# Rounding the second expert's weights on the chip instead of fetching them a second time

## The diff under test

The second expert's `w_hi` is no longer fetched. ScalarE rounds its eight raw pieces into `w_hi`: one piece after each of the hidden tiles 4 to 7 of the first expert's second part, two more after them, ahead of the next expert's row tiles, and two behind those tiles. VectorE subtracts pieces 0 to 3, one each behind its hidden tiles 5, 6 and 7, and one more after the last; POOL subtracts pieces 4 to 7. The counts of `hi_in` fall by one transfer for all later experts and the dense layer.

```diff
--- before.py
+++ after.py
@@ -548,7 +548,7 @@
 
             def split_piece(p, slot, k):
                 pool.wait_ge(raw_in[k], 16 * p)
-                pool.wait_ge(hi_in[k], 16 * p)
+                pool.wait_ge(hi_in[k], 16 * p - 16)
                 pool.tensor_tensor(piece(w_lo, slot, k), piece(w_raw, slot, k), piece(w_hi, slot, k).bitcast(F32), ALU.subtract).then_inc(pieces_split, 1)
 
             def load_weights(p, e, slot, source):
@@ -642,9 +642,12 @@
             pool.wait_ge(tables_ready, 1)
             e = pool.value_load(t_ord[0:1, 1:2], min_val=0, max_val=E - 1)
             pool.wait_ge(head.xb_in[1], 16)
-            load_weights(1, e, 1, w_source)
-            pool.wait_ge(pieces_split, PIECES)
-            split_weights(1, 1)
+            for k in range(PIECES):
+                load_raw(e, 1, w_source, k)
+            pool.wait_ge(pieces_split, PIECES + KD)
+            for k in range(KD, PIECES):
+                pool.wait_ge(early_hi, PIECES + k + 1)
+                pool.tensor_tensor(piece(w_lo, 1, k), piece(w_raw, 1, k), piece(w_hi, 1, k).bitcast(F32), ALU.subtract).then_inc(pieces_split, 1)
             with pool.Fori(1, LONG // 2 + 1) as i:
                 for slot in range(2):
                     p = pool.snap(2 * i + slot)
@@ -779,6 +782,10 @@
                 for t, m in enumerate(row_tiles(HEADS[p])):
                     x_split(head, turns_before(p) + t, x_hi, t, m)
 
+            def round_second(k):
+                act.wait_ge(raw_in[k], 16)
+                act.activation(piece(w_hi, 1, k), piece(w_raw, 1, k), ACT.Copy).then_inc(early_hi, 1)
+
             def first_head():
                 for t, m in enumerate(row_tiles(PART2)):
                     x_split(head, 2 + t, x_hi, t, m)
@@ -786,7 +793,13 @@
                     y_copy(head, t, t, P)
                 for i in range(KF):
                     up_split(head, KF + i, PART2, i)
+                    if i >= KD:
+                        round_second(i - KD)
+                round_second(4)
+                round_second(5)
                 turned_head(1)
+                round_second(6)
+                round_second(7)
                 for t, m in enumerate(row_tiles(PART2)):
                     y_copy(head, 2 + t, 2 + t, m)
 
@@ -1415,11 +1428,18 @@
                 for i in range(KF):
                     up_split(over, KF * b + (i - KF), SHORT, i)
 
+            def split_second(k):
+                dve.wait_ge(early_hi, PIECES + k + 1)
+                dve.tensor_tensor(piece(w_lo, 1, k), piece(w_raw, 1, k), piece(w_hi, 1, k).bitcast(F32), ALU.subtract).then_inc(pieces_split, 1)
+
             def second_part():
                 for t, m in enumerate(row_tiles(PART2)):
                     x_split(head, 2 + t, x_lo, x_hi, t, m)
                 for i in range(KF):
                     up_split(head, KF + i, PART2, i)
+                    if i > KD:
+                        split_second(i - KD - 1)
+                split_second(3)
                 turned_head(1)
 
             second_part()
@@ -1459,7 +1479,7 @@
             def split_ffn(slot, k):
                 if slot == 0:
                     dve.wait_ge(raw_first[k], 32)
-                    dve.wait_ge(hi_in[k], 16 * E)
+                    dve.wait_ge(hi_in[k], 16 * (E - 1))
                 else:
                     dve.wait_ge(raw_last[k // 2], 32)
                     dve.wait_ge(hi_last[k // 2], 32)
```

## What the kernel has to compute

```python
def _moe_ref(x, w_gate, w_noise, noise, w1, w2):       # N, D, E, F = 1536, 512, 8, 1024
    noisy_logits = x @ w_gate + np.log1p(np.exp(x @ w_noise)) * noise
    top2 = np.argpartition(-noisy_logits, 2, axis=1)[:, :2]
    ...
    for e in range(E):
        for k in range(2):
            mask = top2[:, k] == e
            h = np.maximum(x[mask] @ w1[e], 0.0)
            out[mask] += top2_w[mask, k, None] * (h @ w2[e])
    return out

def reference(q, k, v, moe_..., moe2_...):
    x = attention(q, k, v).transpose(0, 2, 1, 3).reshape(1536, 512)
    x = _moe_ref(x, ...)
    h = np.maximum(x @ w_in, 0.0)
    return (s * (h * h) + b) @ w_out
```

## The kernel as it stood

| | us |
|---|---|
| median of 3 runs | 687.7 |
| lowest, highest | 684.88, 688.75 |
| span of the profiled execution | 688.1 |
| TensorE matmul busy (PE) | 672.8 (98%) |
| VectorE busy (DVE) | 263.5 (38%) |
| ScalarE busy (ACT) | 213.3 (31%) |
| GpSimd busy (POOL) | 307.6 (45%) |

### Its profile

How to read it: one execution, slowest core, us unless ns; L and a number is a source line. 1 busy time by engine, 2 the same in 40 slices (tenths; PEclk the granted TensorE clock), 3 DMA queues, 4 the chain that set the end, 5 groups by cost and what they waited for, 6 DMA issues and landing times.

```text
span 688.1 us, 10450 instructions
## 1 busy us (share of the span) xinstructions
PE 672.8 (98%) x4048; PEld 557.1 (81%) x4050; DVE 263.5 (38%) x574; ACT 213.3 (31%) x498; POOL 307.6 (45%) x278
## 2 busy tenths in 40 slices
PE   7999989999999999999999999999999999999998
PEld 3575778888788888888998888888888888888886
DVE  6676776241321214221121155843515235052230
ACT  3775863221221212122121213321324113151231
POOL 1635525768998385888899545102040020200000
PEclk9999989999999999999999999999999999999999
DMA  8998323799989393985969597902020020100001
GB/s 241 283 274 277 125 104 159 268 397 362 364 301 348 127 393 138 332 290 176 402 238 397 196 409 262 383 3 61 1 99 24 1 62 0 62 0 1 1 0 62
DMA packets 53129, 131.15 MB, mean 191 GB/s; under 512 B 6950, under 2 KB 8230, under 8 KB 53078
## 3 DMA queue, kind: packets, MB, share of 16 engines
q0 software_dynamic: 28080, 82.62, 33.8%
q1 hardware_dynamic: 24998, 47.83, 21.3%
HBM read 104.23 MB, written 25.41 MB: 188 GB/s over the span
## 4 chain that ended last, share of the span: by engine, by line
PE 90%; DMA 4%; SPq 2%; issue 1%; POOL 1%; ACT 1%; DVE 0%; ACTq 0%
PE ps L382 27%; PE ps L383 27%; PE ps L384 27%; DMA wg<-in_w_gate_dram 2%; PE ps L1694 2%; PE ps L1628 1%; PE ps L1553 1%; PE ps L1645 1%; SPq L345 1%; DMA xb<-x_sorted 1%; PE ps L1603 1%; POOL x_sorted L585 1%; DMA x_sorted<-x_sb,pos_i 1%; PE ps L1911 1%; PE ps L1548 1%
## 5 line engine op out<-in xcount | busy, mean ns | idle before, releaser
L552 POOL TENSOR_TENSOR w_lo<-w_raw,w_hi 128x1024 fp32r<-128x1024 f32 x56 | 134.4, 2415 | 20.1 <-DMA w_hi<-in_w_pieces_dram 18.4
L1051 DVE SCALAR_TENSOR_TENSOR h_lo<-ps,h_hi 128x192 fp32r<-128x192 f32 (+7 forms) x64 | 35.1, 548 | 192.7 <-ACT h_hi L745 192.7
L382 PE MATMUL ps<-w_hi,h_hi 128*128 128x512 f32 (+2 forms) x216 | 86.8, 402 | 0.0
L382 PE MATMUL ps<-x_hi,w_hi 128*128 128x192 f32 (+7 forms) x256 | 85.8, 335 | 0.0
L384 PE MATMUL ps<-x_hi,w_lo 128*128 128x192 f32 (+7 forms) x256 | 85.7, 335 | 0.0
L383 PE MATMUL ps<-x_lo,w_hi 128*128 128x192 f32 (+7 forms) x256 | 85.6, 334 | 0.0
L745 ACT ACTIVATE h_hi<-ps 128x192 fp32r<-128x192 f32 (+7 forms) x64 | 31.0, 484 | 175.5 <-PE ps L384 175.5
L384 PE MATMUL ps<-w_hi,h_lo 128*128 128x512 f32 (+2 forms) x216 | 84.7, 392 | 0.0
L383 PE MATMUL ps<-w_lo,h_hi 128*128 128x512 f32 (+2 forms) x216 | 84.6, 392 | 0.0
L1475 DVE SCALAR_TENSOR_TENSOR sqr<-relu,sbb 128x512 f32<-128x512 f32 x48 | 36.2, 754 | 113.0 <-ACT relu L916 112.2
L383 PE MATMUL ps<-y_lo,w_hi 128*128 128x512 f32 (+1 forms) x200 | 76.1, 381 | 0.0
(11 more groups left out here) (235 smaller groups left out, 1115.9 us busy)
## 6 DMA issues: line engine op xcount, KB each, us to landing
w_raw<-in_w_pieces_dram POOLq DMA_DIRECT2D x56, 512.0 KB, 14.4
w_hi<-in_w_pieces_dram POOLq DMA_DIRECT2D x56, 512.0 KB, 15.2
x_sorted<-zrow SPq DMA_DIRECT2D x7, 896.0 KB, 14.4
xb<-x_sorted SPq DMA_DIRECT2D x22, 256.0 KB, 7.1
y_sorted<-ysb SPq DMA_DIRECT2D x22, 256.0 KB, 2.0
w_raw<-in_w_pieces_dram SPq DMA_DIRECT2D x8, 512.0 KB, 6.4
w_hi<-in_w_in_dram POOLq DMA_DIRECT2D x8, 512.0 KB, 7.2
w_raw<-in_w_in_dram SPq DMA_DIRECT2D x8, 512.0 KB, 8.4
```

The source lines that it names most:

```text
L382: pe.matmul(acc, l_hi, r_hi, start=start, stop=False, skip_group_check=True)
L552: pool.tensor_tensor(piece(w_lo, slot, k), piece(w_raw, slot, k), piece(w_hi, slot, k).bitcast(F32), ALU.subtract).then_inc(pieces_split, 1)
L1051: dve.scalar_tensor_tensor(out=lo[:, at, i % FT, 0:rows], in0=ps[:, i % FT, 0:rows], scalar=0.0, in1=hi[:, at, i % FT, 0:rows].bitcast(F32 ...
```

## Forecast, written ahead of the run

The prediction took TensorE to bound the kernel. It added a 2.8 us stop to 687.7 us, giving 690.5, less perhaps 0.2 us for lighter DMA traffic: 690.3 us, range 687.0 to 692.8.

## Measured

New time over old: 1.0052, so slower.

The changed kernel takes 692.3 us (median of 14 runs, 689.0 to 695.6), the kernel before 687.8 us beside it (14 runs). The ratio is 1.0052, with a 95% interval of 1.0034 to 1.0070: 3.6 us slower. The forecast was 690.3 us, within a range of 687.0 to 692.8.

A forecast was written before the change was run, and what follows sets the result against it.

The forecast's parts named there:

- dropping 4 MB of transfers and four of POOL's subtractions brings nothing: DMA queues and POOL: the work taken off them is not on the path, so it was given no gain.
- the first roundings and subtractions hide between the hidden tiles: ScalarE, first expert's second part: the first three roundings fall behind hidden tiles over 1.3 us apart and hardly delay them.
- Where TensorE would stop, and for what: TensorE's second group of transposes: waits for x_lo, late because three roundings delay x_hi by about 3.0 us.
- The stop was put at 2.8 us: TensorE's transposes, due about 143.4 us, wait about 2.8 us for x_lo, ending about 146.3; the end moves as much.
- The 0.2 us for lighter traffic: Whole kernel: lighter DMA traffic might give back perhaps 0.2 us, taking 690.5 to 690.3 us.
- The chances: Whole time: faster by over 0.5% 0.05, within 0.5% 0.58, slower by over 0.5% 0.37; expected cost 0.4%.
- VectorE's subtractions end before `x_hi` is there: VectorE ahead of the next expert's row tiles: its subtractions end near 144.4 us, before x_hi is there.

## Review

### Why the prediction was right: ScalarE's queue in front of the row tiles, and a clock that fell behind the stop

The change made the kernel 3.6 us slower (ratio 1.0052, interval 1.0034 to 1.0070), because three roundings of weights stand in ScalarE's order ahead of the next expert's row tiles. ScalarE rounds these into `x_hi`, VectorE makes `x_lo` from that, and TensorE may transpose the third tile only when `x_lo` of the first is ready. TensorE, which bounds the kernel, therefore stops for 2.30 us, and then works at half its clock for 3.4 us, which costs another 1.5 us. With three needless roundings at the same place in the kernel before, and nothing else changed, the kernel was 0.64% slower with the same stop of 2.31 us; with the changed kernel's work moved to other gaps of ScalarE and VectorE the ratio was 0.9990 (0.9965 to 1.0014).

The forecast of 690.3 us had the place and the cause of the stop right. That its size came near was in part luck: the stop was put too long, and a term of 1.5 us was not in the sum at all. "Stretch" below is the distance from ScalarE's work on the last hidden tile (the last block of the first expert's product up) ahead of those row tiles to its work on the third expert's first one, 53.65 us in the kernel before and 57.19 in the changed one.

- **That dropping 4 MB of transfers and four of POOL's subtractions brings nothing** was right. TensorE never waited for weights there. The version with the same savings and no stop is not measurably faster than the kernel before.
- **That the first roundings and subtractions hide between the hidden tiles** was right: the hidden tiles still come 1.34 us apart in the changed kernel (132.11, 133.45 us), as in the kernel before.
- **Where TensorE would stop, and for what** was right: at the second group of transposes, for `x_lo`, which waits for `x_hi`, which waits for three roundings. It is `x_lo` of the first row tile that TensorE waited for, ahead of the third, and not that of the second ahead of the fourth, from which the forecast reckoned.
- **The stop was put at 2.8 us and measured 2.30.** I took each rounding as 1.0 us and forgot how they overlap: three in a row take 2.94 us, start 0.1 us inside the tile before and end 0.1 us inside `x_hi`, and they use up the 0.11 us that ScalarE stood idle there before, so `x_hi` came 2.63 us late. Another 0.3 us were slack: in the kernel before `x_lo` of the first row tile was done at about 142.7 us, and the transpose that needs it began at 142.98. (The forecast's own times, 146.3 and 143.4, give 2.9 and not 2.8.)
- **The price of the clock was left out of the sum.** It is the term that was missing: 1.5 us. With the stop filled by products of zeros, the clock stayed at 1.00 and the stretch was 1.46 us shorter, with the transposes as late as before. The sum in the measured terms is 2.30 + 1.5 - 0.3 = 3.5 us (of the 0.3, about 0.2 come back later, as the next point says), where I had 2.8 - 0.2 = 2.6; the two errors partly cancel, and the size came out a quarter too small.
- **The 0.2 us for lighter traffic** are not shown as such. About as much does come back: the changed kernel is 3.73 us late at the second expert's first hidden tile and 3.54 at the third's, as the second expert's first four hidden tiles come 2.43 us apart and not 2.48. But with one or two needless roundings in the kernel before, at full traffic, they came 2.43 us apart as well, with three or six 2.48; and in the changed kernel with two roundings moved, at light traffic, 2.48. What sets this is open.
- **The chances** followed from the size: with 2.6 us expected, "within 0.5%" got 0.58 and "slower by over 0.5%" 0.37. The measured 0.52% falls just into the second, and its interval holds both. The 3.5 us of the full sum would have put the forecast on that edge.
- **That VectorE's subtractions end before `x_hi` is there** was right, but by 0.64 us only. The last of them ended just as `x_hi` began (141.93 and 141.96 us). With two of the roundings moved away, `x_lo` waited for VectorE in their place, and TensorE still stopped for 1.58 us and lost the clock: 0.42% slower. Moving a subtraction alone changed nothing (stop 2.31 us).

That the clock follows the stop is shown by the runs in which only the stop's length was changed:

| kernel | stop of TensorE | stretch longer by | clock below 1.00 |
|---|---|---|---|
| before, one needless rounding | 0.42 us | 0.19 us | no |
| before, two | 1.37 us | 1.12 us | no |
| changed, two roundings moved away | 1.58 us | 3.11 us | about 3.4 us at half |
| before, three needless roundings | 2.31 us | 3.84 us | about 3.4 us at half |
| before, six | 5.15 us | 7.78 us | about 6.8 us at half, 5.9 of them with work |
| changed, stop filled with zeros | 2.3 us, filled | 2.08 us | no |

The second row and the third differ by 0.2 us of stop and by 2.0 us of loss. Each row is one profile, the last one two; stops of 2.30 and 2.31 us were followed by the fall in all four profiles that have one unfilled. Where between 1.37 and 1.58 us the fall sets in, and whether always at the same length, is not shown. What the clock cost is somewhat under half of the time at half clock in which TensorE worked: 1.5 us beside 3.4, 2.6 beside 5.9. The page "TensorE: Matmul & The Clock Gate" of the Trainium skill, section "The HAM clock gate (the "warmup" mystery)", states that this gate has two levels only, 1.2 and 2.4 GHz; the trace agrees, with windows at 1.00, at 0.50, and between only where it changes.

### What to carry to other kernels

An engine that idles two thirds of the time can still be the wrong place for new work: what counts is what stands behind it in that engine's own order, and whether the bounding engine waits for that next. Here one microsecond of rounding behind one tile is free; behind another the first cost TensorE 0.42 us of stop, and the second and third 0.95 each. Where two engines pass a value on (`x_hi`, then `x_lo`), look for the second wait under the first before moving anything, and when TensorE would stop for some 1.5 us or more, or several times close together, count the clock behind the stop too, or keep TensorE working through it. When single executions differ by more than the effect, compare a stretch between two instructions that stand on either side of the change.

### What the runs showed of the hardware that was not expected

VectorE's small operations on SBUF stretch while POOL subtracts. In the changed kernel (start, duration, engine):

```profile
146.68 2.42 DVE L1343 TENSOR_TENSOR tb<-tb,cst 128x8 f32<-128x8 f32 x1
149.13 2.51 DVE L1344 TENSOR_TENSOR tbh<-onehot,tb 128x192 f32<-128x192 f32 x1
...
142.03 9.40 POOL L650 TENSOR_TENSOR w_lo<-w_raw,w_hi 128x1024 fp32r<-128x1024 f32 x4 [14.97 <-DVE w_lo L1433]
```

The same two took 0.16 and 0.36 us in the kernel before; there one of the operations behind them was caught (`pay<-tb,pos_f`, 1.88 us, and 0.19 in the changed kernel), and ended at 148.13 us, as one of POOL's subtractions did (145.60 + 2.49 = 148.09). In the changed kernel POOL's four subtractions are 9.40 / 4 = 2.35 us each, so they end at about 144.4, 146.7, 149.1 and 151.4 us, and the VectorE operations end at 149.10 and 151.64: each ends within about 0.2 us of the end of one of POOL's, so it seems to be let through then. The page "SBUF — State Buffer" of the Trainium skill, section "SBUF: two separate sides", describes this as a port pair that either engine holds for a whole instruction when VectorE has two inputs in SBUF and POOL reads SBUF too; the trace agrees. It cost nothing here, as VectorE was due next at 153.25 us, 1.0 us after the last of them.

The clock of TensorE fell after single stops of 1.58 us and more and not after 1.37, and a fall cost 1.5 us after stops of 1.58 and 2.31 us and 2.6 us after one of 5.15; in the shortest case that is as much as the stop itself. The fall came 0.3 to 1.4 us after the end of the stops of 1.58 to 2.31 us, and 0.9 us before the end of the one of 5.15. But 1.37 us is no safe length everywhere: in the routing of the kernel before, TensorE stopped for 0.79, 0.92 and 0.98 us within 6 us (ahead of its work at 90.74, 93.81 and 95.87 us), and the clock fell at about 94.9 us, as the last of them began:

```profile
94.00:95.00 1.00, 0.90 (x8) 0.95 0.10 27
95.00:96.00 1.00, 0.13 (x1) 0.50 0.05 20
```

And the execution's first 140 us differ by up to 10.6 us between profiles of nearly the same program, while the last 493.5 us agree within 0.1. Most of that difference is the clock as well. Here are the windows up to hidden tile 7 of the quickest (one needless rounding) and the slowest (stop filled with zeros), with the mean granted clock behind the brackets:

```profile
0.00:137.28 137.28, 125.18 (x1430) 0.98 0.72 226
0.00:147.85 147.85, 132.71 (x1430) 0.92 0.69 211
```

Summed over windows of 1 us, the clock is at half for 6.8 us in the first and for 23.9 us in the second. Half of the difference, 8.5 us, is an estimate of what that cost, out of 10.6. So what makes executions differ from each other is mostly the same fall of the clock that the change set off once more.
